# Attention queues ordered over two score tiles, and Q's second form made by DMA

### What is the reference?

```python
def attention(q, k, v, tau):             # q, k, v: 4 batches x 8 heads x 576 x 64
    scores = q @ k.T / sqrt(64)
    scores = where(scores >= max(scores) - tau, scores, -1e9)
    attn = exp(scores - max(scores))
    attn = attn / (sum(attn) + 1e-9)
    return attn @ v                      # then heads side by side: x, 2304 x 512

def moe(x):                              # w_in 512 x 2048, w_out 2048 x 512
    h = x @ w_in
    g = where(h >= 1, h, where(h <= -1, 0, (h + 1)**2 / 4))
    return g @ w_out

def moe2(x):                             # w_in 512 x 1024, w_out 1024 x 512
    h = x @ w_in
    s = h * exp(h - max(h)) / (sum(exp(h - max(h))) + 1e-9)
    return ((s - mean(s)) / sqrt(var(s) + 1e-6) * g_ln) @ w_out
```

### Which lines change?

The engines' queues in attention are put in an order that repeats over two tiles: VectorE does the maximum of an even tile, the two sum steps for two tiles in one instruction each, and a copy out; then the maximum of the odd tile, the mask of the even one, a copy out and the mask of the odd one. ScalarE and TensorE alternate in the same way, and a tile's transposes are put behind the slot's score. There are six buffers of probabilities in place of three, and ScalarE copies out four of a tile's five transposed blocks in place of three (VectorE one in place of two). Q is transposed in one form only, so a pair has five transposed units in place of seven; GpSimd's `repeat_q` is gone, and the second form is written by two DMA copies on SyncE's queue, each from 64 partitions of `q_t` to the other 64 (2 heads x 640 elements of 4 bytes per partition, 320 KB each). Every score waits for them by `q_swapped`. The loads of V move on that queue.

```diff
@@ -40,12 +40,21 @@
     GROUP_OF = [0, 0, 0, 0, 1, 1, 1, 1, 1]
     GROUPS = 2
+    SUMS_AHEAD = 2 * GROUPS
     WIDE = 2 * P + REM
     RING = 3
-    UNITS = 7
-    UNIT_AT = {0: 0, 1: 1, 2: 2, 4: 3, 6: 4, 7: 5, 8: 6}
-
-    WEIGH_AT = {3: (0, 0, 0, 2), 4: (1, 0, 2, 4), 5: (2, 0, 4, 5), 8: (0, 1, 0, 2), 0: (1, 1, 2, 4), 1: (2, 1, 4, 5)}
+    UNITS = 5
+    REM_UNIT = 2
+    UNIT_AT = {0: 0, 1: 1, 2: 2, 4: 3, 5: 4}
+
+    WEIGH_AT = {0: (0, 0, 1), 1: (0, 1, 3), 2: (0, 3, 4), 3: (0, 4, 5),
+                5: (1, 0, 2), 6: (1, 2, 3), 7: (1, 3, 5)}
+    GROUP_END = (3, 8)
+    COPY_X_AT = {4: 0, 8: 1}
+    TURN_LAG = 4
+    NORM_LAG = 3
+    PR = 6
+    BLOCKS_A = 4
     out_b = out.rearrange("(b s) n -> b s n", b=B)
     q_p = q.rearrange("b (g h) s d -> (b g) h s d", h=2)
@@ -102,7 +111,8 @@
         att = ExitStack()
         q_raw = place(att, "q_raw", [P, 2, NB, D])
         k_raw = place(att, "k_raw", [P, 2, NB, D])
-        q_s = place(att, "q_s", [P, 2, 2, NB, 3, D], F32R)
+        q_s = place(att, "q_s", [P, 2, 2, NB, 2, D], F32R)
+        place(att, "gap_q", [P, 4 * NB * D])
         k_s = place(att, "k_s", [P, 2, 2, NB, 2, D], F32R)
@@ -110,8 +120,7 @@
         k_t = place(att, "k_t", [P, 2, 2, S], F32R)
         v_raw = place(att, "v_raw", [P, 2, 2, NB, D])
         x_sb = place(att, "x_sb", [P, 2, WIDE])
-        place(att, "gap_p", [P, 1600])
-        probs = place(att, "probs", [P, 3, PW])
+        probs = place(att, "probs", [P, PR, PW])
         p_t = [place(att, "p_t0", [P, 2, NB, 2 * P]), place(att, "p_t1", [P, 2, NB, WIDE])]
         row_max = place(att, "row_max", [P, BODY])
         thresh = place(att, "thresh", [P, BODY])
...
@@ -237,6 +246,17 @@
             return PER_CHUNK * (m // FT) + (m % FT + 1 if m % FT < FT - 1 else PER_CHUNK)
+        def is_first(d, e):
+            return isinstance(d, int) and d == 0 and e == 0
+
+        def unit_of(d, e, i):
+
+
+            if is_first(d, e):
+                return i, (bank_c, rows_ps[:, 0, 0, :], rows_ps[:, 0, 1, :], rows_ps[:, 1, 0, :],
+                                            rows_ps[:, 1, 1, :])[i]
+            return i, qk_bank
+
         @block.sync
         def _(sp):
             sp.dma_start(tau_raw[:, :], tau.broadcast_to([P, 1])).then_inc(tau_loaded, 16)
@@ -249,20 +269,25 @@
             def load_v(d, e):
-                need(sp, x_summed, 2 * GROUPS, d, GROUPS * e)
+                need(sp, x_summed, 2 * GROUPS, d, GROUPS * (e - 1) + SUMS_AHEAD)
                 load_rows(v_raw[:, e, :, :, :], v_p, d * 2 + e, v_loaded[e])
+
+            def swap_q(d, e):
+                need(sp, qk_copied, 2 * UNITS, d, UNITS * e + REM_UNIT + 1)
+                for a, b in ((0, D), (D, 0)):
+                    sp.dma_start(q_t[a:a + D, e, 1, :, :].bitcast(F32), q_t[b:b + D, e, 0, :, :].bitcast(F32)).then_inc(q_swapped[e], 16)
             def load_body(d):
                 for e in range(2):
                     p = d * 2 + e
+                    if not isinstance(d, int):
+                        swap_q(d - 1, e)
                     need(sp, q_split, 8, d, 4 * e)
                     load_rows(q_raw, q_p, p, q_loaded)
                     need(sp, k_split, 8, d, 4 * e)
                     load_rows(k_raw, k_p, p, k_loaded)
-                    if e == 1:
-                        load_v(d, 0)
-                    elif not isinstance(d, int):
-                        load_v(d - 1, 1)
+                    if not isinstance(d, int):
+                        load_v(d - 1, e)
             sp.wait_ge(pads_zeroed, PADS)
             def load_piece(i, src):
@@ -290,7 +315,9 @@
             for i in range(RING):
                 load_w1(i)
             load_wo(0)
-            load_v(BODIES1 - 1, 1)
+            for e in range(2):
+                swap_q(BODIES1 - 1, e)
+                load_v(BODIES1 - 1, e)
             def load_x(d, e):
...
@@ -426,12 +441,6 @@
                 need(pool, q_split, 8, d, 4 * e + 2 * h + 1)
                 lo(q_s[:, e, h, :, 1, :], q_raw[:, h, :, :], q_s[:, e, h, :, 0, :], q_split)
-            def repeat_q(d, e, h):
-
-                need(pool, q_split, 8, d, 4 * e + 4)
-                need(pool, qk_turned, 2 * UNITS, d, UNITS * (e - 1))
-                hi(q_s[:, e, h, :, 2, :], q_s[:, e, h, :, 0, :].bitcast(F32), q_repeated)
-
             def split_k(d, e, h):
                 need(pool, k_loaded, 64, d, 32 * (e + 1))
                 need(pool, qk_turned, 2 * UNITS, d, UNITS * (e - 1))
@@ -448,9 +457,9 @@
             def normalise(d, m):
                 c = m % BODY
-                need(pool, inverted, BODY, d, m + 1)
+                need(pool, inverted, TILES, d, m // 2 + 1)
                 settle()
-                pool.tensor_scalar(probs[:, m % 3, 0:S], probs[:, m % 3, 0:S], row_inv[:, c:c + 1], 1.0,
+                pool.tensor_scalar(probs[:, m % PR, 0:S], probs[:, m % PR, 0:S], row_inv[:, c:c + 1], 1.0,
                                    ALU.mult, ALU.mult).then_inc(normed, 1)
             def w1_piece(i):
@@ -471,19 +480,17 @@
                         m = TILES * e + j - BODY
                         if tile_lives(d, m):
                             normalise(d, m)
-                            if tile_lives(d, m + 2):
-                                threshold(d, m + 2)
+                            if tile_lives(d, m + NORM_LAG):
+                                threshold(d, m + NORM_LAG)
                         if not isinstance(d, int) or d < BODIES1:
                             if j < 2:
                                 split_q(d, e, j)
                             elif j < 4 and not (isinstance(d, int) and d == 0):
                                 split_k(d, e, j - 2)
-                            elif j in (6, 7):
-                                repeat_q(d, e, j - 6)
                         else:
                             if m + BODY in W1_SLOTS:
                                 w1_piece(W1_SLOTS.index(m + BODY))
-                        if isinstance(d, int) and d == 0 and e == 1 and j in (3, 5):
+                        if isinstance(d, int) and d == 0 and e == 1 and j in (3, 5, 7):
                             threshold(0, (j - 3) // 2)
             pool.wait_ge(tau_made, 2)
...
@@ -641,40 +648,48 @@
                                          accum_out=row_sum[:, c:c + 1]).then_inc(masked, 1)
             def sum_eps(d, m):
+
                 c = m % BODY
-                need(dve, masked, BODY, d, m + 1)
-                dve.tensor_scalar(row_sum_eps[:, c:c + 1], row_sum[:, c:c + 1], 1e-9, None, ALU.add)\
+                need(dve, masked, BODY, d, m + 2)
+                dve.tensor_scalar(row_sum_eps[:, c:c + 2], row_sum[:, c:c + 2], 1e-9, None, ALU.add)\
                     .then_inc(eps_added, 1)
             def invert(d, m):
                 c = m % BODY
-                need(dve, eps_added, BODY, d, m + 1)
-                dve.reciprocal(row_inv[:, c:c + 1], row_sum_eps[:, c:c + 1]).then_inc(inverted, 1)
+                need(dve, eps_added, TILES, d, m // 2 + 1)
+                dve.reciprocal(row_inv[:, c:c + 2], row_sum_eps[:, c:c + 2]).then_inc(inverted, 1)
             def copy_b(d, m):
                 need(dve, x_summed, 2 * GROUPS, d, summed_before(m))
                 need(dve, turned, 2 * BODY, d, 2 * m + 2)
-                dve.tensor_copy(p_at(m, 3, NB), turned_as(m, turn_b, 2)).then_inc(b_copied, 1)
+                dve.tensor_copy(p_at(m, BLOCKS_A, NB), turned_as(m, turn_b, NB - BLOCKS_A)).then_inc(b_copied, 1)
             def slot(d, m):
                 if tile_lives(d, m):
                     maximum(d, m)
-                if tile_lives(d, m - 1):
-                    mask(d, m - 1)
-                    sum_eps(d, m - 1)
-                if tile_lives(d, m - 3):
-                    copy_b(d, m - 3)
-                if tile_lives(d, m - 1):
-                    invert(d, m - 1)
+                if m % 2 == 0:
+                    if tile_lives(d, m - 2):
+                        sum_eps(d, m - 2)
+                    if tile_lives(d, m - TURN_LAG):
+                        copy_b(d, m - TURN_LAG)
+                    if tile_lives(d, m - 2):
+                        invert(d, m - 2)
+                else:
+                    if tile_lives(d, m - 1):
+                        mask(d, m - 1)
+                    if tile_lives(d, m - TURN_LAG):
+                        copy_b(d, m - TURN_LAG)
+                    if tile_lives(d, m):
+                        mask(d, m)
             def body(d):
                 for m in range(BODY):
                     slot(d, m)
             bodies(dve, BODIES1, body)
-            for m in range(3):
+            for m in range(TURN_LAG):
                 slot(BODIES1, m)
-                for t in ((), (0, 1), (2, 3))[m]:
+                for t in ((), (0, 1), (2, 3), ())[m]:
                     dve.wait_ge(x0_hi, t + 1)
                     dve.tensor_tensor(x_l[:, 0, t, :], x_raw[:, t, :], x_h[:, 0, t, :].bitcast(F32),
```

(191 more changed lines are left out.)

### Where does the old version spend its time?

The page is one execution under the profiler, slowest core; times in us unless marked ns, Lnnn a source line. Parts: engine busy times, 40 slices in busy tenths (PEclk is TensorE's granted clock), DMA queues, the critical chain, the costliest instruction groups (busy, mean ns, idle before and its releaser), DMA issues.

```text
span 1053.0 us, 20323 instructions
## 1 busy us (share of the span) xinstructions
PE 985.4 (94%) x6560; PEld 846.5 (80%) x6560; DVE 554.7 (53%) x1325; ACT 440.1 (42%) x885; POOL 500.4 (48%) x774
## 2 busy tenths in 40 slices
PE   4889999889899877999999999999999999999998
PEld 3766666666666655899999999999999988888886
DVE  4777777777777758453332333233334454434443
ACT  3555655655656547343232323232333432322222
POOL 4566666656565568584333333332337333233330
PEclk9799999999999989999999999999999999999999
DMA  3021211222121223100000000001002321111101
GB/s 90 29 66 46 65 45 65 57 77 75 51 65 45 92 63 124 34 24 24 23 24 23 24 23 22 22 22 52 22 4 88 101 63 40 50 40 47 43 30 31
DMA packets 54103, 50.85 MB, mean 48 GB/s; under 512 B 12848, under 2 KB 45616, under 8 KB 54064
## 3 DMA queue, kind: packets, MB, share of 16 engines
q1 hardware_dynamic: 42608, 36.19, 11.9%
q10 hardware_dynamic: 11456, 14.16, 3.8%
HBM read 36.18 MB, written 14.16 MB: 48 GB/s over the span
## 4 chain that ended last, share of the span: by engine, by line
PE 84%; ACT 6%; issue 4%; DVE 3%; ACTq 1%; DMA 1%; POOL 0%; SPq 0%; POOLq 0%
PE rows_ps L1110 19%; PE rows_ps L1166 9%; PE bank_d L1067 9%; PE rows_ps L1083 8%; PE turn_a L1130 5%; PE turn_b L1130 5%; PE bank_d L1130 5%; PE bank_c L1130 5%; PE bank_d L1188 5%; PE bank_c L1188 5%; PE bank_c L1036 3%; PE turn_a L1048 3%; DVE probs L639 3%; ACT probs L827 3%; PE turn_b L1052 1%
## 5 line engine op out<-in xcount | busy, mean ns | idle before, releaser
L420 POOL TENSOR_TENSOR act_l<-gate,act_h 128x288 fp32r<-128x288 f32 x128 | 103.2, 806 | 228.4 <-ACT act_h L902 228.4
L695 DVE TENSOR_TENSOR gate<-rows_ps,half_relu 128x288 f32<-128x288 f32 x128 | 58.6, 458 | 266.5 <-ACT half_relu L898 266.5
L1083 PE MATMUL rows_ps<-k_t,q_t 128*128 128x288 f32 x640 | 125.3, 323 | 38.3 <-DVE probs L639 32.7
L453 POOL TENSOR_SCALAR probs<-probs,row_inv 128x576 f32<-128x576 f32 x144 | 107.3, 745 | 101.8 <-DVE row_inv L652 101.1
L1110 PE MATMUL rows_ps<-x_h,wi_h 128*128 128x288 f32 x512 | 152.1, 297 | 0.0
L1110 PE MATMUL rows_ps<-x_h,wi_l 128*128 128x288 f32 x512 | 151.5, 296 | 0.0
L1110 PE MATMUL rows_ps<-x_l,wi_h 128*128 128x288 f32 x512 | 150.9, 295 | 0.0
L1083 PEld LDWEIGHTS rows_ps<-k_t,q_t 128*128 128x128 f32 x640 | 92.3, 194 | 61.0 <-DVE probs L639 43.3
L633 DVE TENSOR_REDUCE row_max<-rows_ps 128x1 f32<-128x576 f32 x144 | 109.1, 757 | 42.8 <-PE rows_ps L1083 41.0
L797 ACT ACTIVATE p_t<-turn_a 128x384 f32<-128x384 f32 x144 | 71.0, 493 | 143.6 <-PE turn_a L1048 126.4
L639 DVE SCALAR_TENSOR_TENSOR probs<-rows_ps,thresh,probs 128x576 f32<-128x576 f32 x144 | 116.8, 811 | 14.8 <-ACT probs L827 9.5
(11 more groups left out here) (144 smaller groups left out, 2205.0 us busy)
## 6 DMA issues: line engine op xcount, KB each, us to landing
stage<-in_moe_w_in SPq DMA_DIRECT2D x24, 256.0 KB, 3.0
x_raw<-x_scratch SPq DMA_DIRECT2D x8, 576.0 KB, 4.0
x_scratch<-x_sb ACTq DMA_DIRECT2D x8, 576.0 KB, 3.1
q_raw<-in_q SPq DMA_DIRECT2D x16, 256.0 KB, 2.9
k_raw<-in_k SPq DMA_DIRECT2D x16, 256.0 KB, 3.4
v_raw<-in_v SPq DMA_DIRECT2D x16, 256.0 KB, 2.7
wo_raw<-in_moe_w_out SPq DMA_DIRECT2D x8, 512.0 KB, 4.3
y_raw<-x_scratch SPq DMA_DIRECT2D x16, 256.0 KB, 2.9
```

What stands on the lines that cost most here:

```text
L420: pool.tensor_tensor(dst, src, rounded.bitcast(F32), ALU.subtract).then_inc(done, 1)
L453: pool.tensor_scalar(probs[:, m % 3, 0:S], probs[:, m % 3, 0:S], row_inv[:, c:c + 1], 1.0, ALU.mult, ALU.mult).then_inc(normed, 1)
L1083: ins = pe.matmul(rows_ps[:, m % 2, a, 0:HS], q_t[:, e, o, head, cols], k_t[:, e, head, HS * a:HS * (a + 1)], start=(i == 0), stop=(i == l ...
```

### What were the times without the change?

| | before |
|---|---|
| device time, median of 3 runs | 1052.93 us (1052.38 to 1053.7) |
| profiled execution, its own time | 1054.79 us |
| its span | 1053.0 us |
| mean granted TensorE clock | 0.988 of full speed |
| TensorE busy | 985.4 us (94%) |
| VectorE busy | 554.7 us (53%) |
| ScalarE busy | 440.1 us (42%) |
| GpSimd busy | 500.4 us (48%) |
| DMA, mean over the span | 48 GB/s |
| `q_raw` load: 256 KB, from issue to landing | 2.9 us |
| last block of attention sums copied out of its bank | 430.4 us |

### What was expected?

TensorE was taken to bound attention, a loop through maximum, exponential and mask closing in: 25.1 - 1.4 - 1.1 = 22.6 us a pair, 35 us over some 14 pairs. 1052.9 - 35 + 6 gave about 1024 us, range 1011 to 1041.

### Faster or slower?

New time over old: 0.9508, so faster.

The changed kernel takes 1001.44 us (median of 4, 1000.26 to 1002.46) against 1053.32 us, a ratio of 0.9508 with a 95% interval of 0.9491 to 0.9524: 51.9 us less. The forecast was 1024 us, range 1011 to 1041; the direction was right, the size too small by nearly half.

What follows compares the result with a forecast made beforehand.

Steps and rivals of the forecast that it cites:

- what the order returns: Attention, TensorE's idle time ahead of the scores: about half of 2.2 us a pair comes back, 1.1 us.
- a slot without weighted sums: Attention slots lacking weighted sums: still go at VectorE's pace, about 2.3 us, so only half the idle time returns.
- The work removed from TensorE: Attention: two of seven transposed units per pair and a third of the small one, about 1.4 us, on the path.
- The overhead: Start, final sums and GpSimd's splits: 6 us added to the forecast time.
- The first score: Start of attention: a copy behind the first loads, taking 3 to 4 us, delays it by 1 to 2 us.
- The end: End of attention: the final group of sums comes one slot later, about 1 us.
- GpSimd's threshold: GpSimd's queue in attention: splits stand in front of thresholds needed sooner; 3 us taken off the gain.
- 35 less 6 us: Whole kernel: 2.5 us less a pair over some 14 undisturbed pairs gives 35 us, against 6 us added.
- 25.1 us a pair: Attention before the change, 78 to 390 us: 112 score tiles at 2.79 us each give this time per pair of heads.
- the bound lies with TensorE: Attention: TensorE, busy 22.4 us of each pair, bounds the stage; a loop through maximum, exponential and mask closes in.
- only the first score waits for a copy: Copies between partition halves: about 14 us to land, so no cost in steady state; only the start moves.
- the gain would come from both work and idle time: Attention, each pair: 1.4 us from TensorE's removed work and 1.1 us from returned idle time, 2.5 us less.

### Why was the forecast right in direction and too small?

- **The main cause is the order of the queues over two tiles, together with the ring of six probability buffers that it needs.** With Q's second form copied by DMA, six buffers and ScalarE copying out four of a tile's five transposed blocks (the 4 to 1 split), but the old order, the kernel took 1053.8 us, as much as before; with the order too, 1001.4 us. TensorE's idle time in a pair fell from 3.32 us to 0.64 (from 78 to 286 us, where all idle and busy times here are taken). The same order with three buffers took 1201.2 us. The order comes with sum steps for two tiles and other places for the weighted sums and the transposed units, and these were not tried apart.
- **The failed step is the size of what the order returns.** The forecast took TensorE's idle time, 2.2 us a pair ahead of the scores, and expected half of it back, 1.1 us or 15 us over 14 pairs, on the ground that a slot without weighted sums still goes at VectorE's pace of about 2.3 us. Measured, the order took a pair from 24.31 to 20.85 us, 3.46 us less, and the kernel 52.4 us; from the kernel before to the changed one, idle time fell by 1.89 us a pair (2.53 to 0.64). No row holds a single slot to 2.3 us: in the changed kernel two scores with no weighted sums between them start at 213.93 and 215.09 us, 1.16 us apart, and VectorE is busy 164.19 of 208 us, 16.5 us a pair or 1.83 a tile. TensorE, busy 201.57 of those 208 us, is the nearer bound.
- **The work removed from TensorE was sized about right.** It was put at 1.4 us a pair. With the copies by DMA as the only change, TensorE's busy time fell by 1.30 us a pair (22.05 to 20.75), and the pair by 1.07. In the changed kernel, where nearly all of TensorE's work is on the path, eight more transposes a pair lengthened it by 0.89 us. The other 0.54 us of the 1.84 by which busy time fell in all came with the order, though the same matmuls run: a unit's four transposes take 0.60 us right behind other transposes and 0.66 where they stood before (273 and 287 ns each), which makes a little under half of it. What makes the rest is open; the ends of matmuls are modelled.
- **The overhead was put at 6 us, and outside 13 of the pairs there was a gain of 5.3.** The first score came 2.4 us later, where 1 to 2 was said, because it waits for two copies of 4.0 us. The end was worse than the 1 us said: the last two pairs gave 1.2 us in place of the 7.5 of two steady ones. But the first pair, from its first score to its last copy, took 6.5 us less, which a gain over 14 pairs leaves out. For GpSimd's threshold 3 us were taken off. It did hold masks, 8.2 us in 208, and TensorE's waits for masks, for whatever reason, were 6.1 us in that stretch; how much of them the threshold makes is not shown. Instead of 35 less 6 us, 48.5 plus 5.3 were gained in the profiled execution.
- **A reading that did no harm.** The forecast's 25.1 us a pair comes from 78 to 390 us, and in the last 8 us of that stretch TensorE is busy only 3.29 us, so it is not all steady. Pair by pair the kernel before takes 24.58 us. The forecast used the difference of two pairs only, so its sum does not change.
- **What the forecast left out.** It did not look at ScalarE. The view of waits of the kernel before, in 78 to 286 us, had this line:

```profile
ACT p_t L797 <- PE turn_a L1048: 65.3, 43, 2.9
```

  ScalarE stood up to 2.9 us at a copy that waited for transposes, and the next exponential stands behind that copy in its queue. An idle engine off the critical path looks harmless; here its wait was inside the loop. Moving the exponential ahead of the copy, alone, took the kernel with copies and six buffers from 1042.2 to 1030.5 us. The forecast also had no term for the ring, which is worth 1.1 us in the old order and 200 in the new one, or for the 4 to 1 split, which costs 11.7 us in the old order and 4.7 in the new one.
- **Right:** that the bound lies with TensorE, closed in on by the loop through maximum, exponential and mask; that only the first score waits for a copy; that the gain would come from both work and idle time. In time, though, an error of 37 us on the order was partly offset by the 11.7 us of the split, so the forecast came out nearer than its step did.
- **Open:** within the two-tile order, how much the merged sum steps, the places of the weighted sums and those of the units give. With ScalarE's exponential first and TensorE's score first as well, still one tile at a time, the kernel took 1052.8 us, 22 us more than with the exponential alone. At full granted clock that is 0.71 us a pair, some 11 us by estimate; the profiled execution lost more in stretches in which the clock fell to half. Why the 0.71 us arise was not taken apart.

The sum of the steps, in medians: copies -9.8, ring -1.1, split +11.7, order -52.4, together -51.7 us, with the comparison of before and after at -51.9.

### What carries over to other kernels?

Where two engines wait for each other in the same stretch, look at the order of all the queues in the loop, and at what stands in front of the ready instruction on the engine that seems idle: a wait inside the loop is paid whoever owns it. Giving the queues an order over two tiles lets light and heavy slots share their time, but the depth of the buffers must follow the order: test the two together, since here the deeper ring alone gave 1 us, while the new order made the kernel 147 us slower than before with the shallow ring and 52 us faster with the deep one. When an estimate says that a per-tile pace bounds every slot, check whether it bounds each slot or only their mean.

### What did the runs show of the hardware?

- The two copies of a pair between partition halves, 320 KB each, land in 4.0 us in the median (3.4 to 4.5). As the only change they raised the DMA engines' busy share in 78 to 286 us from 0.20 to 0.32; at the changed kernel's faster pace it was 0.38. The instructions compared did not become longer: VectorE's mask took 811 ns before and 814 after, the score's matmul 317 ns in both.
- With three buffers TensorE was busy 145.17 of 208 us in 78 to 286, and its granted clock there was 0.90 in the mean, against 1.00 in the same stretch of the changed kernel. The score's matmul then averaged 339 ns in place of 317. How much of the 200 us that makes was not separated from the waits. The window, and two microseconds of it: TensorE idle at the full clock (2.4 GHz), then busy at half (1.2 GHz).

```profile
78.00:286.00 208.00, 145.17 (x888) 101.92 (x888) 98.07 (x275) 87.86 (x158) 85.83 (x160) 0.90 0.23 63
...
172.00:173.00 1.00, 0.00 (x0) 0.00 (x0) 0.27 (x1) 1.00 (x2) 0.00 (x0) 1.00 0.00 0
...
176.00:177.00 1.00, 1.00 (x5) 0.84 (x5) 0.00 (x0) 0.00 (x0) 1.00 (x3) 0.50 0.00 0
```
